# Four stages of an attention unit moved to other slots of the feed-forward schedule

**Profiler page.** How to read it: one execution, slowest core, us unless ns; L and a number is a source line. 1 busy time by engine, 2 the same in 40 slices (tenths; PEclk the granted TensorE clock), 3 DMA queues, 4 the chain that set the end, 5 groups by cost and what they waited for, 6 DMA issues and landing times.

```text
span 606.6 us, 8557 instructions
## 1 busy us (share of the span) xinstructions
PE 598.6 (99%) x3552; PEld 520.8 (86%) x3552; DVE 231.9 (38%) x499; ACT 171.2 (28%) x352; POOL 179.0 (30%) x120
## 2 busy tenths in 40 slices
PE   8998999999999999999999999999999999999998
PEld 5877888878888888889999999999999999999997
DVE  3653333343433633353333333333333333333332
ACT  3456564264443433231111111111111111111110
POOL 3558748434352246670320320321400000000000
PEclk9999999999999999999999999999999999999999
DMA  7965333303300132310110111011100000000012
GB/s 223 305 192 205 89 102 101 92 11 100 101 1 1 33 106 98 104 44 0 53 44 6 46 44 52 1 45 52 44 1 0 1 1 0 1 1 0 2 44 86
DMA packets 12655, 36.91 MB, mean 61 GB/s; under 512 B 1481, under 2 KB 5481, under 8 KB 12617
## 3 DMA queue, kind: packets, MB, share of 16 engines
q1 hardware_dynamic: 11884, 33.89, 17.4%
q10 hardware_dynamic: 732, 2.48, 1.3%
HBM read 34.30 MB, written 2.06 MB: 60 GB/s over the span
## 4 chain that ended last, share of the span: by engine, by line
PE 95%; DVE 1%; POOL 1%; ACT 1%; DMA 1%; issue 1%; SPq 0%; POOLq 0%
PE bank L465 10%; PE bank L466 10%; PE bank L464 10%; PE bank L474 9%; PE bank L475 9%; PE bank L473 9%; PE bank L461 6%; PE bank L462 5%; PE bank L484 4%; PE bank L486 4%; PE bank L485 4%; PE bank L415 3%; PE bank L377 2%; PE bank L489 2%; PE bank L488 2%; PE bank L391 2%
## 5 line engine op out<-in xcount | busy, mean ns | idle before, releaser
L707 ACT ACTIVATE g_hi<-bank 128x512 fp32r<-128x512 f32 x96 | 57.4, 598 | 270.4 <-PE bank L466 270.4
L475 PE MATMUL bank<-dn_hi,g_hi 128*128 128x320 f32 x384 | 118.7, 309 | 0.0
L474 PE MATMUL bank<-dn_lo,g_hi 128*128 128x320 f32 x384 | 118.6, 309 | 0.0
L473 PE MATMUL bank<-dn_hi,g_lo 128*128 128x320 f32 x384 | 118.5, 309 | 0.0
L884 DVE SCALAR_TENSOR_TENSOR g_lo<-bank,g_hi 128x512 fp32r<-128x512 f32 x96 | 66.2, 691 | 121.0 <-ACT g_hi L707 121.0
L466 PE MATMUL bank<-xT,up_hi 128*128 128x512 f32 x288 | 112.2, 390 | 0.0
L465 PE MATMUL bank<-xT,up_lo 128*128 128x512 f32 x288 | 112.2, 390 | 0.0
L464 PE MATMUL bank<-xT,up_hi 128*128 128x512 f32 x288 | 112.1, 389 | 0.0
L894 DVE SCALAR_TENSOR_TENSOR acc<-bank,probs,acc 128x320 f32<-128x320 f32 x96 | 52.9, 551 | 99.0 <-PE bank L475 99.0
L473 PEld LDWEIGHTS bank<-dn_hi,g_lo 128*128 128x128 f32 x384 | 72.1, 188 | 0.9
L474 PEld LDWEIGHTS bank<-dn_lo,g_hi 128*128 128x128 f32 x384 | 72.1, 188 | 0.9
(11 more groups left out here) (131 smaller groups left out, 709.2 us busy)
## 6 DMA issues: line engine op xcount, KB each, us to landing
up_raw<-up_d SPq DMA_DIRECT2D x12, 768.0 KB, 5.5
negB<-floors_d SPq DMA_DIRECT2D x10, 512.0 KB, 4.0
dn_raw<-down_d SPq DMA_DIRECT2D x8, 640.0 KB, 3.9
kvo<-kvo_d SPq DMA_DIRECT2D x9, 488.0 KB, 6.1
qk<-qk_d SPq DMA_DIRECT2D x18, 160.0 KB
dw_raw<-down_d SPq DMA_DIRECT2D x4, 640.0 KB, 9.9
carB<-carries_d SPq DMA_DIRECT2D x16, 80.0 KB
out_d<-acc SPq DMA_DIRECT2D x2, 640.0 KB, 3.2
```

The lines of the kernel that those rows point to most:

```text
L473: mm(dst[:, 0:DM], g_lo[:, par, f, toks], dn_hi[s][:, f, :], start=f == 0, stop=False)
L474: mm(dst[:, 0:DM], g_hi[:, par, f, toks], dn_lo[s][:, f, :], start=False, stop=False)
L475: last = mm(dst[:, 0:DM], g_hi[:, par, f, toks], dn_hi[s][:, f, :], start=False, stop=f == NF - 1)
L707: go(g_hi[:, j % 2, f, :], UPB[f][:, :], ACT.Relu).then_inc(hi2_done, 1)
```

**Timings so far.**

- time, median of 3 runs: 612.95 us (611.69 to 624.21)
- the profiled execution: time, span: 608.43 us, 606.6 us
- PE busy: 598.6 us (99%), 3552 matmuls
- PEld / DVE / POOL / ACT busy: 520.8 / 231.9 / 179.0 / 171.2 us
- chain that ended last: PE 95%, DVE, POOL, ACT, DMA and issue 1% each
- granted PE clock: 9 tenths or more in all 40 slices
- DMA: 36.91 MB, mean 61 GB/s

**Task.**

```python
# attention, for every batch and head, t = 0 .. 767
m_new = np.maximum(f_gate[t] + m, i_gate[t])
f_stab, i_stab = np.exp(f_gate[t] + m - m_new), np.exp(i_gate[t] - m_new)
C = f_stab * C + i_stab * outer(v[t], k[t])          # 40 x 40 state
n = f_stab * n + i_stab * k[t]
y[t] = sigmoid(o_gate[t]) * (C @ q[t]) / np.maximum(abs(n @ q[t]), 1.0)
# first layer: 1536 tokens, 320 -> 2048 -> 320
h = x @ w_in
x = (h * (1.0 / (1.0 + np.exp(-1.702 * h)))) @ w_out
# second layer: 4 experts, 320 -> 1024 -> 320
p = domain_probs / (domain_probs.sum(-1, keepdims=True) + 1e-09)
for e in range(4):
    out += p[:, e:e + 1] * (np.maximum(x @ w1[e], 0.0) @ w2[e])
```

**Patch.** Offsets of four entries change. STATE and INTER go from slot 4 to slot 5, where VALUES and FINISH already are; GATE stays in slot 4 and moves ahead of INTER in the dictionary. TRANSPOSE goes from slot 7 to slot 9, which is slot 2 of the next unit, the slot of its KEYS and SCORE; the earlier unit's TRANSPOSE comes first there. The last unit of a group has its TRANSPOSE in slot 30 of 0 to 31 instead of 28. Nothing else is touched: the same instructions run, with the same waits, and the first four units keep their own order.

```diff
-BESIDE = {CARRIED: 0, ARGS: 0, KEYS: 2, EXPS: 1, SCORE: 2, WEIGH: 3, INTER: 4, STATE: 4, GATE: 4,
-          VALUES: 5, FINISH: 5, TRANSPOSE: 7}
+BESIDE = {CARRIED: 0, ARGS: 0, KEYS: 2, EXPS: 1, SCORE: 2, WEIGH: 3, GATE: 4, INTER: 5, STATE: 5,
+          VALUES: 5, FINISH: 5, TRANSPOSE: 9}
 EARLY = (WEIGH,)
 BESIDE_PITCH = 7
```

**Effect.** Change in run time: +0.75%.

| | kernel before | changed kernel |
|---|---|---|
| first comparison: ratio, interval | | 1.0075 [1.0051, 1.0099] |
| second comparison: ratio, interval | | 1.0060 [1.0021, 1.0099] |
| median of the runs compared | 611.84 us (73 runs, 606.82 to 616.24) | 615.39 us (27 runs, 611.18 to 619.71) |
| granted clock, mean of these runs | 0.994 | 0.988 |

The kernel is slower by 0.6 to 0.75%, some 4 us, where a gain of 2 us had been forecast. It is one of the shorter ones: its mean clock is 0.994, where the median run of the changed kernel takes 2.8 us more at 0.989.

What follows compares the result with a forecast made beforehand. PE was taken to bound the kernel, busy 99% of the span. Savings of 1.6 and 0.5 us made 2.1 off 612.95, taken as 2.0: 611.0 us forecast, range 608.3 to 613.3.

Steps and rivals of the forecast that it cites:

- Nothing is added on PE: On PE, the small matmuls in their new slots were taken to cost nothing extra: 0 us set against the savings.
- the price of a visit: On PE, going from fp32r to float32 matmuls and back: 0.20 us behind STATE, 0.07 behind VALUES, 0.08 behind the transposes.
- The term of 1.6 us: INTER, STATE and VALUES as one block in all 8 units would save the 0.20 us behind STATE: 1.6 us.
- The term of 0.5 us: Transposes joining the next unit's SCORE in 6 of 8 units would save 0.08 us each: 0.5 us.
- part of the price might stay: Part of the price may belong to each kind of float32 matmul and stay, so 2.0 us was taken, not 2.1.
- The split at the group's end: After a group's last transposes: the split needs 1.45 us, the slot left lasts 1.8; next group's first up tile should not wait.
- DVE's additions: DVE can add the state product during the 1.71 us of VALUES on PE, so FINISH starts no later.
- The rival that was named: Late split and up banks' release make PE wait some 0.5 us per unit: about 615 us; no separate chance given.

**Why the prediction was wrong.**

**The main cause.** The change put INTER, STATE and VALUES, three stages of an attention unit on PE, back to back. That is 3.4 us in which PE does only small float32 matmuls, and behind some of these blocks the granted clock of TensorE falls from 2.4 to 1.2 GHz for about a slot, in which matmuls of 512 columns start 0.43 us apart instead of 0.23: 1.6 us for eight of them. It happened behind four of eight units in one profile and behind two in another. Over the runs compared the mean clock was 0.994 before and 0.988 after; 0.006 of 611 us is 3.6 us, and the medians are 611.84 and 615.39 us, 3.5 apart. Moving INTER and STATE alone into the slot of VALUES, with the transposes left where they were, gave the whole loss (ratio 1.0065, clock 0.989); the whole change with four wide bf16 matmuls on zeros between STATE and VALUES, 3.6 us of extra work in all, took the time from 615.3 to 612.1 us at a clock of 0.997; three slots for the three stages gave 609.7 us at 0.999.

The agreement of 3.6 and 3.5 us is rougher than it looks, because a low clock does not cost the same everywhere. At a mean clock of 0.994 the kernel before took 608.6 to 609.7 us in twelve runs and the changed one 611.2 to 612.8 in seven. With SCORE done four times, the run whose clock was low from 6 to 12 us, ahead of the layer, took 627.1 us, no more than its runs at a full clock (627.0 to 629.8). The profiled run of the changed kernel is a better count: its two falls of 1.6 us stand beside the layer, and 612.56 less 3.2 is 609.4 us (an estimate). The kernel before took 606.8 to 609.4 at a full clock, and 608.43 in its profiled run; the 1 us that is left to that one isn't traced.

**The step that failed.** Two steps did. The first is the one called "Nothing is added on PE": the sum took away two visits and put the new places of the small matmuls at nothing, which holds only if every matmul keeps its clock. The profile before showed 9 or more in all 40 slices, but that was the clock of one execution of one schedule. Measured, the new order costs about 3.5 us of lost clock. PE was busy throughout the blocks behind which the clock fell, so no look at waits could find it. The Trainium skill ("TensorE: Matmul & The Clock Gate", part 1, on the HAM clock gate) says that the chip sets this clock "based on how busy the PE has been recently". The trace agrees: the clock is at its lower level for a part of one 20 us stretch (0.93 in the mean), right behind one block of small matmuls. The section on HAM oscillation of that page of the Trainium skill tells of idle gaps between matmuls. One kind of fall here does stand beside such a gap (below), but in the stretch of 20 us the records show none (20.00 of 20.00 us busy at a clock of 0.93), so there the measurement decides: a busy engine lost its clock. The second step is that the price of a visit would be saved.

**The term of 1.6 us.** That the 0.20 us behind STATE would be saved, eight times, was wrong. The 0.43 us behind STATE did vanish, but VALUES took 1.91 us instead of 1.71. By the timeline the three stages cost 3.62 us apart and 3.61 together. So leaving out the wide matmuls between STATE and VALUES saves nothing. Parting INTER from STATE, on the other hand, does cost 0.2 us: in slots of their own they took 1.22 and 0.81 us, in one slot 1.82. **The term of 0.5 us** for the transposes fell the same way: 1.64 us apart, 1.63 with SCORE. The forecast had said that part of the price might stay; all of it did. So of the 2.1 us of the forecast nothing came.

**What held.** The other engines fit the new order. The split at the group's end had been named as the tight place, with 1.45 us for it and 1.8 us to spend; it took 1.33 us and was done 0.36 us before the next group's first up tile started, which didn't wait. DVE's additions made no new wait. PE's wait for POOL at the first unit stayed (2.3 us ahead of STATE before, 2.6 ahead of the up tile after). The rival that was named, PE waiting some 0.5 us per unit for late splits and banks, was not what happened: that its time, 615 us, was the measured one is luck. A wait of that kind shows up only when the transposes are moved alone: then INTER waits 1.8 us for DVE, and runs at a full clock took 609.7 to 610.8 us instead of 606.8 to 609.4.

**Length or kind.** It is not the length of the float32 stretch. With SCORE repeated to 3.8 us in the kernel before the clock stayed at 1.000; with VALUES repeated to 3.4 us it was 0.990 (four runs), with falls behind two of eight blocks in the profile; with STATE doubled, which makes the block longer, it was 0.995 (six runs) and so no lower. What the kinds differ in that matters to the chip isn't settled by these runs, nor why the clock falls behind some units and not behind others that run the same instructions.

**Falls beside a wait.** Not every fall stands behind a block. PE waits for POOL at the first unit beside the layer, and in several kernels the clock fell at that wait: with the transposes moved alone, 1.4 us after 2.3 us of waiting and without a block of three stages; with STATE behind VALUES, where PE waited 2.63 us and the next 512-column matmuls already started 0.43 us apart, up to 67.4 us; and with INTER and VALUES together and STATE apart, where the clock was low from 58.4 to 68.7 us and the ratio 1.0151 (three runs). The wait alone is not enough: with the wide matmuls between STATE and VALUES it was 2.6 us too, and seven of ten runs had a full clock. With SCORE repeated three or four times the wait was 0.5 us or none, and eleven of twelve runs had a full clock, more than the kernel before with 11 of 73. So this wait is a likely place for the falls of the kernel before, and may have a share in those of the changed kernel at its first unit. No run takes the wait away and changes nothing else, so this stays open.

**What to carry to other kernels.**

When TensorE bounds a kernel, moving its small matmuls together can cost more than the switches it saves: look at the granted clock behind each block and beside each wait, in several executions, before counting distances between matmuls. Keep blocks of small matmuls apart by the wide ones that must run anyway; if they can't be, a few wide matmuls between them can pay for themselves. An extra distance at a switch should be added up over the whole block, from the last ordinary matmul before it to the second after it, since it may move to the next row instead of going away.

**What the runs showed of the hardware.**

- The granted clock fell to its lower level behind a block in which PE had not idled by the records: at 177.24 us, behind 3.4 us of INTER, STATE and VALUES, in the stretch 160 to 180 us with PE busy 20.00 us.
- It also fell beside a wait: in the kernel with STATE behind VALUES PE had waited 2.63 us until 54.55 us, and 512-column matmuls then started 0.43 us apart (55.15, 55.57).
- 3.8 us of 64 SCORE matmuls (40 rows, 128 columns) left it at 1.000 in five of six runs, where the kernel before had 0.994 in the mean.
- The clock doesn't repeat from one execution to the next: the same file gave 0.978 to 0.994 and, with it, 611.2 to 619.7 us.
- Repeating SCORE cost less than its matmuls: three times took 621.4 us, 9.6 over the median before (611.84), for 8 x 1.8 = 14.3 us of added work (48 matmuls at 2.88 us against 16 at 1.09). Part of it is the better clock, and part POOL's wait at the first unit, 2.3 us before and 0.5 here.
